# Routing an expert layer while its first two tiles already run: two tiles at fixed rows, gates computed per chunk

### What does this kernel compute?

```python
for t in range(S):                                   # S = 768, batch 4, 8 heads of 48
    cur = np.einsum('bhd,bhe->bhde', u[None] * kt, vt)
    y[:, :, t] = np.einsum('bhd,bhde->bhe', rt, state + cur)
    state = w[None, :, :, None] * state + np.einsum('bhd,bhe->bhde', kt, vt)
...
logits = xn @ en.T / tau                             # xn, en: rows of norm 1; 8 experts
expert_idx = np.argmax(logits, axis=1)
probs = softmax(logits); gate_w = probs[np.arange(N), expert_idx]
out[mask] = gate_w[mask, None] * (np.maximum(x[mask] @ w1[e], 0.0) @ w2[e])   # 384 -> 1024 -> 384
...
xn = x / rms * rms_g
return (silu(xn @ w_gate) * (xn @ w_val)) @ w_out    # 384 -> 1536 -> 384
```

### What does the change do?

- Two tiles, `EARLY = 2`, become the first two of expert 0 and lie at fixed rows (128 and 256 of its region). Each is used if expert 0 has that many rows by the chunk before (after chunks 4 and 5 of 6), else the tile runs over zeros. Their loads wait for the scatters of the earlier chunks alone.
- The rows of tile 0 are loaded and transposed within the last attention chunk. Tiles 0 and 1 run right after attention, and the last logits and counts stand between the passes of tile 0. On VectorE the chain of the tables is cut up and mixed with the tiles' work; tile 2 comes after the tables, among them `crow_i` (where results are stored).
- Each row takes its 8 logits, its sum of squares, the root and its token number along (395 numbers instead of 384) through `x_rows` and `y_rows`, a second DMA for each store among them. The table `meta` and its 24 indirect DMAs are gone. VectorE and ScalarE compute the gates of the next chunk in each chunk of the gated stage, by 16 short VectorE operations and a sigmoid.
- In the first attention chunk the product with the (zero) state is left out, and the clearing of the state; in the last chunk the state's update and its product `Kh` by `Vn` are left out, with 5 transposes of `ident` put in per step. The attention loop is unrolled.
- At the start of the gated stage the first chunk is transposed by column block and not by batch, and 12 transposes of `ident` are gone.

```diff
-    ST = NT + E
+    EARLY = 2
+    ST = NT + E + EARLY
...
-            sp.wait_ge(s_row0, 1)
-            first_row = sp.value_load(row0_i[0:1, 0:1], min_val=0, max_val=REG)
-            landed = sp.value_load(row0_i[0:1, 1:2], min_val=16 * (CH - 1), max_val=16 * CH)
+            early_rows = []
             sp.wait_ge(s_zt, 16 * E)
-            for i in range(B):
-                wait_alone(sp, s_scat[i], landed)
-            load_rows(first_row)
+            sp.wait_ge(s_z0, 16)
+            for k in range(EARLY):
+                sp.wait_ge(s_row0, k + 1)
+                early_rows.append(sp.value_load(row0_i[0:1, k:k + 1], min_val=0, max_val=P * EARLY))
+                for i in range(B):
+                    sp.wait_ge(s_scat[i], 16 * (CH - EARLY + k))
+                if k > 0:
+                    sp.wait_ge(s_xp, k)
+                load_rows(early_rows[k])
...
             total = all_tiles(sp)
-            weights_of(0)
-            for i in range(B):
-                sp.wait_ge(s_scat[i], 16 * CH)
-            second_row = row_of(1)
-            sp.wait_ge(s_xp, 1)
-            load_rows(second_row)
-            next_tile(1)
+            sp.wait_ge(s_last, 16 * B)
+            third_row = row_of(EARLY)
+            sp.wait_ge(s_xp, EARLY)
+            load_rows(third_row)
             sp.wait_ge(s_crow, 1)
-            store(0)
+            store(0, early_rows[0])
+            next_tile(EARLY)
+            store(1, early_rows[1])
...
-            gates(0, NT)
+            pool.wait_ge(s_we, 2)
...
             link(dve.tensor_tensor(cnt8[:, :], base[:, :], ereg[:, :], ALU.subtract))
+            relus(0, 0)
             link(dve.tensor_tensor(tmp3[:, :, :], ...))
             link(dve.tensor_reduce(ntl[:, :], tmp3[:, :, :], AX.X, ALU.add))
+            lows(0, 0)
+            relus(0, 1)
...
+            lows(0, 1)
+            rows_low(1)
...
             dve.sem_inc(s_route, 1)
+            relus(1, 0)
+            lows(1, 0)
+            relus(1, 1)
+            lows(1, 1)
+            first_weights_low(1, CH - 1)
...
+            dve.tensor_copy(crow_i[0:1, :], xf[0:1, :]).then_inc(s_crow, 1)
+            rows_low(EARLY)
...
                     if f == 3 and more:
                         state = factors(c + 1)
+                    if f == 1 and more:
+                        gate_logits(c + 1, True)
+                    if f == 2 and more:
+                        gates(c + 1)
...
-                            pe.matmul(bank[4][:, cols], RT[:, i, q, :], St[:, b, q, :],
-                                      start=True, stop=False)
+                            if not start:
+                                pe.matmul(bank[4][:, cols], RT[:, i, q, :], St[:, b, q, :],
+                                          start=True, stop=False)
...
-            logits(NT)
-            keep_warm(6)
-            x_transposes(NT, 1, B - 1)
-            keep_warm(4)
-            logits(NT + 1)
-            keep_warm(9)
-            counts(CH - 1).then_inc(s_cnt, 1)
-            keep_warm(10)
-            pe.wait_ge(s_slot, CH)
-            keep_warm(12)
-            pe.wait_ge(s_row0, 1)
-            keep_warm(42)
-            row_tile(0)
-            keep_warm(12)
-            pe.wait_ge(s_route, 1)
+            logits(NT)
+            x_transposes(NT, 1, B - 1)
+            pe.wait_ge(s_lo, 2 * CH - 1)
+            tile(0, 0, {2: lambda: logits(NT + 1), 7: last_counts})
+            tile(1, 0, {})
+            pe.wait_ge(s_route, 1)
```

More of the change, by code:

```diff
@@ L186, in attention_moe_glu_kernel, with last_group @@
         TB, TWOS_FROM = P // 32, 7
-        MORE = B - DC
+        ATTENTION = ((0, 1), (1, CH // 2 - 1), (CH // 2 - 1, CH // 2))
+        def last_group(first, half):
+            return first == CH // 2 - 1 and half == 1
         start_at = []
@@ L311, in expert_tiles @@
             total = all_tiles(eng)
-            edges = sorted({0, GU_FIRST, GU_FIRST + GU_SLICES, NT, *also, *(j + 1 for j in also)})
+            edges = sorted({EARLY, GU_FIRST, GU_FIRST + GU_SLICES, NT, *also, *(j + 1 for j in also)})
             for first, end in zip(edges, edges[1:]):
@@ L548, in _, with scatter @@
             decayed_k(2, 32)
-            def scatter(half, i):
+            def scatter(half, i, landed):
                 pool.indirect_dma_start(
-                    out=x_sorted,
+                    out=x_rows,
                     out_offset=bass.IndirectOffsetOnAxis(ap=slot_u[:, half, i:i + 1], axis=0),
-                    in_=Yb[:, half, i, :], in_offset=None).then_inc(s_scat[i], 16)
-            for first, end in ((0, 1), (1, CH // 2)):
-                with pool.Fori(first, end) as c2:
+                    in_=Yb[:, half, i, :], in_offset=None).then_inc(landed, 16)
+            for first, end in ATTENTION:
+                for c2 in range(first, end):
                     for half, b in itertools.product(range(2), range(B)):
@@ L594, in _ @@
                 pool.dma_start(raw, src.rearrange("(c p) n -> p c n", p=P)).then_inc(s_gur, 16)
[L595 to L599, removed]
             def next_expert(ep, i):
@@ L662, in _, with extras, rows_high @@
             act.activation(emb_sq[:, :], emb8[:, :], ACT.Copy, scale=emb_n[:, 3:4]).then_inc(s_embn, 1)
+            def extras(c, half):
+                act.wait_ge(s_nsq, B * (c + 1) + 1)
+                act.activation(Yb[:, half, :, NRM:NRM + 1], Yb[:, half, :, SSQ:SSQ + 1], ACT.Sqrt)
+                act.copy(Yb[:, half, :, TOK:TOK + 1], tokn[:, B * c:B * c + B].unsqueeze(2))
+                act.wait_ge(s_ch, 4 * c + 2)
+                act.copy(Yb[:, half, :, DM:SSQ], bank[7][:, E * B * c:E * B * (c + 1)]
+                         .rearrange("p (t e) -> p t e", e=E)).then_inc(s_xtra, 1)
+            def rows_high(j, of=6):
+                act.wait_ge(s_xp, j + 1)
+                act.copy(XTH[:, :, :], cut(bank[of], DC, P)).then_inc(s_xh, 1)
+            act.wait_ge(s_pool0, 16)
             part = WN // CH
-            for first, end in ((0, 1), (1, CH // 2)):
-                with act.Fori(first, end) as c2:
+            for first, end in ATTENTION:
+                for c2 in range(first, end):
                     for half, b in itertools.product(range(2), range(B)):
@@ L670, in _ @@
                         g = B * c + b
-                        k_columns(g + 2)
+                        if not last_group(first, half) or b < B - 1:
+                            k_columns(g + 2)
                         if first > 0 or half > 0 or b > 0:
@@ L674, in _ @@
                             act.copy(xTs[:, :, :], cut(bank[6], DC, P)).then_inc(s_xts, 1)
+                        if b == 1 and (first > 0 or half > 0):
+                            extras(c - 1, 1 - half)
                         if first == 0 and half == 0 and b == 1:
@@ L747, in first_squares @@
                     squares(0, b)
-            expert_tiles(act, tile, {NT - 3: first_squares, NT - 2: lambda: roots(0)})
+            for j in range(EARLY):
+                tile(j, None)
+            expert_tiles(act, tile, {NT - 4: lambda: sigmoids(0), NT - 3: first_squares, NT - 2: lambda: roots(0)})
             act.wait_ge(s_we, E)
-            for b in range(B):
-                high_rows(0, b, FIRST_BANK[b])
+            for d in range(DC):
+                first_high_rows(d)
             def chunk(c, more):
@@ L902, in first_weights_low, with early_tile, rows_low, relus @@
                                   W_high[e][:, cols], ALU.subtract).then_inc(s_lo, 1)
+            def early_tile(k, c):
+                got, room = early[0:1, k:k + 1], early[0:1, 4:5]
+                dve.wait_ge(s_rc, 4 * c + 2)
+                if k == 0:
+                    dve.tensor_scalar(got, base[0:1, 0:1], 2.0 * P, None, ALU.is_ge)
+                    dve.tensor_scalar(row0_i[0:1, 0:1], base[0:1, 0:1], 2.0 * P, float(P), ALU.is_ge, ALU.mult)\
+                        .then_inc(s_row0, 1)
+                else:
+                    link(dve.tensor_scalar(room, early[0:1, 0:1], -float(P), base[0:1, 0:1], ALU.mult, ALU.add))
+                    dve.tensor_scalar(early[0:1, 5:6], early[0:1, 0:1], float(P), float(P), ALU.mult, ALU.add)
+                    link(dve.tensor_scalar(got, room, 2.0 * P, None, ALU.is_ge))
+                    dve.tensor_scalar(row0_i[0:1, 1:2], early[0:1, 5:6], got, None, ALU.mult).then_inc(s_row0, 1)
+            def rows_low(j, of=6):
+                dve.wait_ge(s_xh, j + 1)
+                dve.tensor_tensor(XTL[:, :, :], cut(bank[of], DC, P), XTH[:, :, :], ALU.subtract)\
+                    .then_inc(s_xl, 1)
+            def relus(j, q):
+                dve.wait_ge(s_h, 2 * j + q + 1)
+                for k in (2 * q, 2 * q + 1):
+                    dve.tensor_scalar(hr[:, k * QW:(k + 1) * QW],
+                                      bank[2 + q][:, k % 2 * QW:(k % 2 + 1) * QW], 0.0, None,
+                                      ALU.max).then_inc(s_hr, 1)
+            def lows(j, q):
```

(135 more changed lines are left out.)

312 lines of the change are left out of this document (135 added, 177 removed).

### What did one profiled run look like?

One profiled execution on the slowest core, in us unless ns is written; L12 is line 12 of the kernel. 1 busy time (PEld: TensorE's weight loads), 2 busy tenths in 40 slices (PEclk: granted clock), 3 DMA queues, 4 the chain that ended last, 5 costly groups with the idle time before them and its releaser, 6 DMA issues.

```text
span 901.1 us, 15584 instructions
## 1 busy us (share of the span) xinstructions
PE 883.5 (98%) x5262; PEld 792.4 (88%) x5263; DVE 494.5 (55%) x984; ACT 275.7 (31%) x566; POOL 318.2 (35%) x281
## 2 busy tenths in 40 slices
PE   8999999999999999999999999999999999999996
PEld 7999999888888888888888988998898898898886
DVE  5687888754665653745447427715804833752430
ACT  3233323222322322343343133224225314421320
POOL 6678888637775453866300000010010010000001
PEclk9999999999999999999999999999999999999999
DMA  7694545254986483885310100010010010000000
GB/s 281 201 327 157 188 149 186 78 189 104 300 291 209 134 294 81 295 284 167 104 36 1 53 17 0 25 45 0 0 70 0 0 61 9 0 18 18 0 9 27
DMA packets 41263, 99.29 MB, mean 110 GB/s; under 512 B 5833, under 2 KB 23505, under 8 KB 41233
## 3 DMA queue, kind: packets, MB, share of 16 engines
q0 software_dynamic: 19184, 52.92, 17.4%
q1 hardware_dynamic: 19872, 42.84, 14.7%
q10 hardware_dynamic: 2176, 3.15, 1.0%
HBM read 82.55 MB, written 16.34 MB: 110 GB/s over the span
## 4 chain that ended last, share of the span: by engine, by line
PE 42%; issue 41%; DMA 6%; POOL 5%; DVE 3%; ACT 1%; POOLq 0%; SPq 0%; DVEq 0%; ACTq 0%
PE bank L1333 9%; PE bank L1180 5%; PE bank L1182 5%; PE bank L1181 5%; PE bank L1289 4%; PE bank L1286 3%; DMA out<-Ob,tok_u 3%; POOL meta L597 2%; PE bank L1264 2%; PE bank L1340 2%; DMA W_high<-in_moe_w 2%; PE bank L1277 2%; POOL out L621 2%; PE bank L1206 1%; PE bank L1223 1%
## 5 line engine op out<-in xcount | busy, mean ns | idle before, releaser
L621 POOL DMA_INDIRECT out<-Ob,tok_u x24 | 23.6, 984 | 434.8 <-ACT Ob L775 434.8
L1150 DVE TENSOR_TENSOR tt<-bank,hf 128x512 f32<-128x512 f32 x72 | 49.8, 691 | 197.1 <-ACT hf L759 196.4
L1180 PE MATMUL bank<-XFH,GU_high 128*128 128x512 f32 x396 | 154.0, 389 | 0.0
L1181 PE MATMUL bank<-XFL,GU_high 128*128 128x512 f32 x396 | 154.0, 389 | 0.0
L1182 PE MATMUL bank<-XFH,GU_low 128*128 128x512 f32 x396 | 154.0, 389 | 0.0
L1182 PE MATMUL bank<-WOH,HTL 128*128 128x384 f32 x288 | 96.3, 334 | 0.0
L1180 PE MATMUL bank<-WOH,HTH 128*128 128x384 f32 x288 | 96.3, 334 | 0.0
L1181 PE MATMUL bank<-WOL,HTH 128*128 128x384 f32 x288 | 96.2, 334 | 0.0
L514 POOL TENSOR_TENSOR W_low<-W_raw,W_high 128x1536 fp32r<-128x1536 f32 (+2 forms) x24 | 84.3, 3517 | 24.4 <-DMA W_high<-in_moe_w 23.3
L761 ACT CAST HTH<-hf 128x512 fp32r<-128x512 f32 x72 | 44.7, 621 | 155.5 <-DVE hf L1156 155.5
L1181 PEld LDWEIGHTS bank<-XFL,GU_high 128*128 128x128 f32 x396 | 74.3, 188 | 15.4
(11 more groups left out here) (230 smaller groups left out, 1744.1 us busy)
## 6 DMA issues: line engine op xcount, KB each, us to landing
tok<-in_rkv SPq DMA_DIRECT2D x26, 576.0 KB, 4.0
W_raw<-in_moe_w POOLq DMA_DIRECT2D x12, 768.0 KB, 13.1
W_high<-in_moe_w POOLq DMA_DIRECT2D x12, 768.0 KB, 15.0
Rt<-in_r_t SPq DMA_DIRECT2D x26, 256.0 KB, 4.4
W_raw<-in_moe_w POOLq DMA_DIRECT2D x6, 1024.0 KB, 7.7
W_high<-in_moe_w POOLq DMA_DIRECT2D x6, 1024.0 KB, 10.2
xr<-x_sorted SPq DMA_DIRECT2D x28, 192.0 KB, 5.2
y_sorted<-y_out SPq DMA_DIRECT2D x27, 192.0 KB, 4.2
```

What stands on the lines that cost most here:

```text
L621: pool.indirect_dma_start(out=out, out_offset=bass.IndirectOffsetOnAxis(ap=tok_u[:, row_tile:row_tile + 1], axis=0), in_=Ob[:, t % 2, :], ...
L1150: dve.tensor_tensor(tt[:, :], bank[f % 2][:, :], hf[:, f % 2, :], ALU.mult)\
L1180: pe.matmul(dst, lh, rh, start=first, stop=False)
L1181: pe.matmul(dst, lh, rl, start=False, stop=False)
```

### What were the times without the change?

| | |
|---|---|
| median of 3 runs | 900.62 us (900.14 to 900.63) |
| the profiled execution: its own time, its span | 902.69 us, 901.1 us |
| TensorE matmul busy | 883.5 us (98%) |
| VectorE, ScalarE, GpSimd busy | 494.5 us (55%), 275.7 us (31%), 318.2 us (35%) |
| transposes of the constant `ident` (L1191), 92 of them, from 165.9 to 179.8 us | they compute nothing that is used |
| TensorE's longest wait in the expert stage, for the weights of an expert (L1333 <- SPq L398) | 0.4 us, once |
| indirect DMAs of the gates (L597) on GpSimd, x24 | from 193.6 to 223.7 us |

### What was predicted before the run?

TensorE was taken to bound the kernel nearly everywhere, except between attention and the experts, where VectorE makes tables. Gains of 7.5, 2.5, 1 and 0.4 us were summed to about 11 us, giving 889.5 us, between 884 and 897 us.

### What happened to the run time?

Run time stayed within half a per cent, up by 0.41%.

The changed kernel took 903.14 us (median of 6 runs, 900.94 to 908.15), against 900.38 us for the kernel before: the ratio is 1.0041, with a 95% interval of 1.0022 to 1.0060. It is a little slower, where 11 us less had been forecast.

What follows compares the result with a forecast made beforehand.

Steps and rivals of the forecast that it cites:

- The step of the forecast that failed: Gated stage: the added short VectorE operations fit within the slack of one block, counted as nothing.
- The early tiles: Between attention and experts: 12.5 us to fill, less 2 us waits in tile 0 and 3 before tile 2, leaving 7.5.
- some 3 us more: Before tile 2: TensorE waits for the storing table and the tile's low rows, both made by VectorE, some 3 us.
- Attention: First chunk: products with the state go, about 4 us, of which 2.5 counted; the last chunk gives 1 us.
- The gates' indirect DMAs: On GpSimd, ahead of the weights of expert 2: they leave, which gives 0.4 us.
- The way to the other side: Expert 0 has too few rows, so an extra tile of 9.7 us; ends near 903 us; chance of slower 0.06.

### Why was the prediction wrong?

**The main cause of the measured outcome** is the gate computation that the change puts on VectorE behind tile 19 of the expert stage. It meets GpSimd's split of the next expert's weights into high and low parts. In the changed kernel a copy of 128x4 numbers took 2.99 us beside a split and ended 0.01 us after it, a 128x512 subtraction with both inputs in SBUF 3.15 us instead of 0.68; the relus of tile 20 came late, TensorE stood for 5.4 us, and then ran at 1.2 GHz for some 6 us (granted clock 0.50 from 374 to 380 us). The tile took 17.9 us instead of 9.6. With the computation moved one tile later, clear of the split, and nothing else changed, the kernel took 895.1 us instead of 903.1, and instead of 0.41% slower (0.22 to 0.60) than the kernel before it was 0.64% faster (0.39 to 0.88). Leaving out the one copy did not help (903.6 us): other operations of the row were held. The Trainium skill, in "SBUF — State Buffer", section "Who interferes with whom", says that GpSimd and VectorE's faster modes for copies, casts and operations by constants share one pair of ports, which one instruction holds to its end, and that a VectorE operation with two inputs in SBUF contends with a GpSimd instruction that reads SBUF. The traces agree: each held operation is of these kinds and ends with or soon after a split (2.99, 3.15 and, with the copy left out, 3.47 and 2.87 us). Operations with a scalar per partition, of one number per partition, ran beside a split and were not held (four in 0.58 us). The page lets an operation into those modes only when its operands meet conditions, and no run here shows whether the scalar or the size kept these out.

**The step of the forecast that failed.** It said of the gates: "In the gated stage the added short VectorE operations lie within the slack of one block, and I count nothing." For the gated stage this was right (451.2 us against 451.1). But the first of the six computations stands in the expert stage, and the forecast gave it no term at all. The profile before had a sign: of the 18 subtractions of 128x512 there, each in a tile of the expert stage, eight took 0.68 to 0.70 us and ten took 1.33 to 4.44 us beside splits (3.83 us at 375.4 us, beside a split that ended at 378.7). TensorE's list of waits has none for relus then: VectorE had time to spare. The change spent that time. This term is 8 us of the 13.6 us by which the forecast missed. (Its terms, 7.5, 2.5, 1 and 0.4 us, add up to 11.4; it rounded them to 11.)

**The early tiles** were expected to give 7.5 us: 12.5 us of filled time, less 2 us of waits in tile 0 and 3 us before tile 2. The mechanism was right, and so was its first part: from the last attention product to the first expert product it was 15.1 us and is 1.5, and tiles 0 and 1 take 3.0 us longer than before, so 10.6 us had been won when tile 1 ended, against 10.5 forecast. What was mis-sized is the wait before tile 2, "some 3 us more": it was 5.9 us, and behind it tile 2 took 3.0 us longer, 1.3 of them by the slow clock and 1.5 for a late row load, so 8.9 us in all. Of the 7.5 us 1.7 were left. The forecast took this wait for VectorE's (the table of where results are stored, and the low rows), whose part was 1.7 us, and did not follow SyncE's queue, where a store of two DMAs and a row load stand between that table and the start: 4.2 us. Taking the start out of the queue's way did not give the time back: so changed the kernel took 902.8 us instead of 903.1, and the wait stood before the next tile, because each store waits for the one before it, and its second DMA held the next store for 8.6 us there. With the second DMA sent apart and a tile later, the starts of two tiles moved ahead and the gates a tile later, the kernel took 892.7 us, its profiled execution 887.9. That is 2.4 us less than with the gates moved alone, with intervals that overlap, so by the times it is not shown that this term came back. In that profiled execution it did: tile 4 began 13.0 us earlier than in the kernel before, where the changed kernel's began 7.8 us earlier.

**Attention** was expected to give 3.5 us and gave 5.1 in the profiled execution (its last product starts at 159.75 us instead of 164.82). Some 1.7 us of it are the clock and not the change: from 20 to 30 us the granted clock was 0.83 before and 1.00 after. In three variants with the same attention stage it was 0.83 there too, and their last attention product started at 161.3 to 161.5 us, 3.3 to 3.5 us earlier than before: what was forecast.

**The gates' indirect DMAs** were expected to give 0.4 us, the wait for an expert's weights, which is gone. Between the first products of tiles 3 and 20 the lead grew by 4.4 us, from 6.8 to 11.2. Before, TensorE also waited 0.7 us for a row load at 214.7 us and 1.35 at 343.1, its longest wait in that stage, the second behind the reading back of the gates' table; no such wait stands there after. These three are 2.5 us. That the DMAs caused them was not tried apart, and the other 2 us are open.

**The way to the other side** that the forecast named, an early tile that runs over zeros, did not happen: both kernels store 27 tiles. A time of 903 us came by another road.

**What stays open.** The trace after is of an execution at 900.9 us, and the median is 2.2 us higher. The kernel before spread over 1.3 us in the same 6 runs (3.0 us in 21 others), the changed one over 7.2, and the variants over 5 to 11. The mean granted clock was 0.997 in the profiled execution before and 0.985 to 0.990 in the six after. The traces show two places where the clock differs from execution to execution: 0.83 or 1.00 from 20 to 30 us, worth some 1.7 us, and the stretch behind the pause of 2.8 us ahead of the gated stage, where it was 0.66 in one variant (440 to 450 us) whose gated stage took 452.8 us, against 451.1 to 452.2 in the others. Whether such places make up the whole spread is not shown.

### What carries over to other kernels?

Before short work is put on an engine, look at what its neighbour does in that very stretch: an operation of 0.17 us took 3 us beside GpSimd's work, and an engine with half its time free had none to spare there. A wait that is removed shows what stood behind it, so follow the queue that gives the start signals through all it does before the next one. A store whose successor waits for it should not carry a second DMA in that wait: in a stretch where a large load is under way it landed 8 us after its issue, however few its bytes. Give such a piece its own semaphore.

### What did the runs show of the hardware?

How long these DMAs took to land followed what else was moving, and not their size. While the 4.6 MB of the gated stage's weights were being loaded (DMA share 0.88 from 186 to 196 us) in the changed kernel, a DMA of 5.5 KB in 128 pieces of 44 bytes, issued at 186.5 us, landed after 8.3 us, and a row load of 192 KB, issued at 188.1 us, after 9.2. In a quieter stretch (share 0.37 from 222 to 226 us) the same two kinds took 2.2 and 2.4 us (issued at 223.6 and 227.0 us). Issued right behind the 192 KB store, the small DMA looks like the slow one, with a median of 6.4 us against 3.1; sent apart and a tile later its median is 3.7 us, and that of the 192 KB store 4.4.

TensorE's clock fell after a wait of 5.4 us and after one of 5.9 us. The windows of the kernel after around the first (busy us of each engine in the order TensorE, its weight loads, VectorE, ScalarE, GpSimd; granted clock, share of the DMA engines, GB/s):

```profile
360.00:370.00 10.00, 8.98 (x50) 7.79 (x48) 8.44 (x16) 3.88 (x8) 8.84 (x3) 1.00 0.97 282
370.00:380.00 10.00, 5.60 (x19) 4.71 (x20) 6.06 (x22) 1.22 (x3) 1.41 (x1) 0.67 0.01 1
380.00:390.00 10.00, 10.00 (x56) 8.87 (x56) 4.28 (x10) 4.14 (x9) 4.26 (x6) 0.99 0.43 145
```

With the start of tile 2 moved ahead, its wait of 0.7 us left the clock at 1.00. So a wait of over 5 us cost more than its own length: products 0.43 us apart instead of 0.23 until the clock was back.
